# Warm-up products ahead of the first chunk, one stack of queries moved to another queue, expert numbers computed earlier, last products in bank order

### What is the reference?

```python
def _attn_ref(q, k, v, a_re, a_im):          # B, H, S, D = 4, 8, 768, 48
    mag = np.sqrt(a_re * a_re + a_im * a_im)
    scale = np.minimum(mag, 0.999) / (mag + 1e-06)
    a_re_n, a_im_n = (a_re * scale, a_im * scale)
    for t in range(S):
        ar, ai = (a_re_n[:, :, t, :, None], a_im_n[:, :, t, :, None])
        new_re = ar * S_re - ai * S_im
        new_im = ar * S_im + ai * S_re
        kv = np.einsum('bhd,bhe->bhde', k[:, :, t], v[:, :, t])
        S_re, S_im = (new_re + kv, new_im)
        y[:, :, t] = np.einsum('bhd,bhde->bhe', q[:, :, t], S_re)

def _moe_ref(x, w_skip, w_gate, w1, w2):     # x is 3072 x 384, E = 8, F = 1024
    do_compute = x @ w_skip > 0
    xc = x[do_compute]
    logits = xc @ w_gate
    e_idx = np.argmax(logits, axis=1)
    ...                                      # gate_w: softmax weight of the chosen expert
    for e in range(E):
        h = np.maximum(xc[mask] @ w1[e], 0.0)
        y[mask] = gate_w[mask, None] * (h @ w2[e])
    out[do_compute] = xc + y

def _moe2_ref(x, w_in, w_out):               # 384 -> 2048 -> 384
    h = np.maximum(x @ w_in, 0.0)
    return h * h @ w_out
```

### What was edited?

Between the end of the prefixes and the first chunk, TensorE runs 24 products of constants, in six lots, each behind a semaphore of that stretch. The first stack of queries is issued from ScalarE's queue, no longer from SyncE's. In routing, the expert numbers (`eid`) and the number of tiles come ahead of the slots. ScalarE casts the first w1 ahead of its copy of the gates, and VectorE takes its low part only after GpSimd has issued the two gathers of tile 0 (a new increment of `s_rk`). The ten products of constants ahead of the dense layer become three. In the last block of the dense layer the last two steps of `down` go bank by bank, and each bank is copied out when it is done.

```diff
@@ SyncE
             stack_k(0)
-            stack_q(0)
             load(2)
@@ GpSimd
             rows_to(tabi[:, 0:SUB], xg, s_xg)
+            gp.sem_inc(s_rk, 1)
             gp.wait_ge(s_gst, 16)
@@ ScalarE
             squared(2)
+            act.wait_ge(s_qu, 1)
+            for h in range(2):
+                for s in range(2):
+                    act.dma_start(Qt[half(s), 0, h].rearrange("p c t -> p (c t)"), Qu[half(h), s, :]).then_inc(s_qr[0], 16)
...
             act.sem_inc(s_gh, SUB)
+            w1_part(0)
             act.wait_ge(s_gtr, 1)
             act.copy(gateT, bank[6][0:32, 0:P]).then_inc(s_gtc, 1)
             ...
-            w1_part(0)
             x_part(0)
@@ VectorE
             then(dve.tensor_tensor(base_e[:, :], cum_e[:, :], cnt_e[:, :], ALU.subtract))
+            then(dve.tensor_tensor(cmpj[:, :, :], tj[:, :, :], bc(cum_e[:, :], 1, TT), ALU.is_ge))
+            then(dve.tensor_reduce(eidf[:, :], cmpj[:, :, :], AX.X, ALU.add))
+            dve.tensor_scalar(eid[:, :], eidf[:, :], float(E - 1), None, ALU.min).then_inc(s_eid, 1)
+            dve.tensor_scalar(ntile[:, :], cum_e[:, E - 1:E], 1.0, None, ALU.max).then_inc(s_ntile, 1)
             dve.wait_ge(s_rank, 2)
...
             lanes_of(1)
-            (the same four operations)
             for n in range(2, 4):
                 lanes_of(n)
...
-            w1_part(0)
-            x_part(0)
             dve.wait_ge(s_tab, 1)
             for x in hT:
                 dve.memset(x[:, :, SL:SLOT].bitcast(F32), 0.0)
+            dve.wait_ge(s_rk, 5)
+            w1_part(0)
+            x_part(0)
             for n in range(AHEAD):
                 wi_low(n)
-            dve.wait_ge(s_rk, 5)
+            dve.wait_ge(s_rk, 6)
...
-                dve.wait_ge(s_y2, i * GC + GC + RING)
+                if not last:
+                    dve.wait_ge(s_y2, i * GC + GC + RING)
                 for n in range(KC):
+                    if last:
+                        dve.wait_ge(s_y2, i * GC + GC - 1 + n + RING)
                     dve.wait_ge(s_yo[n], i * 16 + 16)
                     dve.tensor_copy(ob[:, n, :], bank[n]).then_inc(s_ob, 1)
@@ TensorE
                 pe.wait_ge(s_zst, 1)
+                pe.wait_ge(s_const, 5)
+                spin(4, 7)
+                pe.wait_ge(s_u, 1)
+                spin(3, 7)
+                pe.wait_ge(s_inv, 1)
+                spin(2, 7)
+                pe.wait_ge(s_kin, 2)
+                spin(3, 7)
+                pe.wait_ge(s_ku, 1)
+                spin(4, 7)
+                pe.wait_ge(s_qu, 1)
+                spin(8, 7)
                 turns(0)
                 scores(0)
...
-            spin(4, 7)
+            spin(2, 7)
             pe.wait_ge(s_lh, 1)
-            spin(6, 7)
+            spin(1, 7)
...
-                down(i, GC - 2)
-                down(i, GC - 1)
+                if not last:
+                    down(i, GC - 2)
+                    down(i, GC - 1)
+                    return
+                for m in range(KC):
+                    for n in (GC - 2, GC - 1):
+                        pe.wait_ge(s_h2l, i * GC + n + 3)
+                        done = three_passes(bank[m], [w[:, n, m * P:(m + 1) * P] for w in wo],
+                                            [h[:, n % RING, :] for h in h2], False, n == GC - 1)
+                    done.then_inc(s_y2, 1)
```

More of the change, by code:

```diff
@@ L1518, in _ @@
             lanes_of(1)
[L1519 to L1522, removed]
             for n in range(2, 4):
@@ L1670, in _, with spin @@
                     square_sums(j * 2 + u, u)
+            def spin(n, b=1):
+                for _ in range(n):
+                    pe.matmul(bank[b][:, 0:P], ident[:, :], causal[:, :], start=True, stop=True)
             pe.wait_ge(s_fl, 3)
@@ L1796, in _ @@
             stage2_read(pe)
-            def spin(n, b=1):
-                for _ in range(n):
-                    pe.matmul(bank[b][:, 0:P], ident[:, :], causal[:, :], start=True, stop=True)
             for n in range(1, 7):
```

### What did one profiled run look like?

How to read it: one execution, slowest core, us unless ns; L and a number is a source line. 1 busy time by engine, 2 the same in 40 slices (tenths; PEclk the granted TensorE clock), 3 DMA queues, 4 the chain that set the end, 5 groups by cost and what they waited for, 6 DMA issues and landing times.

```text
span 921.6 us, 14757 instructions
## 1 busy us (share of the span) xinstructions
PE 799.1 (87%) x4835; PEld 694.0 (75%) x4835; DVE 627.7 (68%) x1107; ACT 475.9 (52%) x801; POOL 109.1 (12%) x154
## 2 busy tenths in 40 slices
PE   3555504989899997799999999999999999999997
PEld 2333304978888896799999988888888888888886
DVE  5999997989999886687888666434444444443433
ACT  8988855776777833455656633333333333332322
POOL 4000002001000001355555500000000000000000
PEclk9995655999999998799999999999999999999999
DMA  8811115687777765978687440200300300000000
GB/s 248 268 23 22 17 21 149 199 239 224 248 246 244 241 204 185 346 279 289 207 273 275 110 64 0 59 11 1 69 1 0 69 1 1 35 1 0 35 1 34
DMA packets 112171, 113.76 MB, mean 123 GB/s; under 512 B 66493, under 2 KB 83670, under 8 KB 111734
## 3 DMA queue, kind: packets, MB, share of 16 engines
q1 hardware_dynamic: 99026, 89.84, 33.2%
q10 hardware_dynamic: 9060, 12.60, 3.9%
q0 software_dynamic: 4032, 10.63, 3.5%
HBM read 73.57 MB, written 17.71 MB: 99 GB/s over the span
## 4 chain that ended last, share of the span: by engine, by line
PE 62%; DVE 2%; DMA 1%; issue 0%; SPq 0%; ACT 0%; POOL 0%; DVEq 0%
PE psD L1831 8%; PE psD L1830 8%; PE psD L1829 8%; PE psT L1829 6%; PE psT L1831 6%; PE psT L1830 6%; PE psS L1830 4%; PE psS L1829 4%; PE psS L1831 4%; PE psY L1831 1%; PE psY L1830 1%; PE psY L1829 1%; DMA xg<-rows,tabi 1%; PE psS L1732 1%; PE psY L1709 0%; PE psX L1741 0%
## 5 line engine op out<-in xcount | busy, mean ns | idle before, releaser
L1629 DVE TENSOR_TENSOR r<-rl 128x512 f32<-128x512 f32 x96 | 66.5, 692 | 133.8 <-ACT rl L1112 133.8
L1112 ACT ACTIVATE rl<-psD 128x512 f32<-128x512 f32 x96 | 57.4, 598 | 189.0 <-PE psD L1831 188.3
L1829 PE MATMUL psD<-xlT_hi,wi_hi 128*128 128x512 f32 x288 | 112.3, 390 | 0.0
L1830 PE MATMUL psD<-xlT_lo,wi_hi 128*128 128x512 f32 x288 | 112.2, 390 | 0.0
L1831 PE MATMUL psD<-xlT_hi,wi_lo 128*128 128x512 f32 x288 | 112.2, 390 | 0.0
L1321 DVE TENSOR_TENSOR h_lo<-r,h_hi 128x512 fp32r<-128x512 f32 x96 | 66.5, 693 | 65.8 <-ACT h_hi L1115 65.8
L1115 ACT CAST h_hi<-r 128x512 fp32r<-128x512 f32 x96 | 59.6, 620 | 74.0 <-DVE r L1629 74.0
L1829 PE MATMUL psT<-h_hi,wo_hi 128*128 128x512 f32 x192 | 74.8, 390 | 0.0
L1830 PE MATMUL psT<-h_lo,wo_hi 128*128 128x512 f32 x192 | 74.8, 390 | 0.0
L1831 PE MATMUL psT<-h_hi,wo_lo 128*128 128x512 f32 x192 | 74.8, 390 | 0.0
L1830 PEld LDWEIGHTS psD<-xlT_lo,wi_hi 128*128 128x128 f32 x288 | 54.1, 188 | 11.2
(11 more groups left out here) (245 smaller groups left out, 2017.0 us busy)
## 6 DMA issues: line engine op xcount, KB each, us to landing
w1r<-in_moe_w SPq DMA_DIRECT2D x9, 1536.0 KB, 7.6
qk<-in_qkh SPq DMA_DIRECT2D x24, 512.0 KB, 4.1
w2r<-in_moe_w SPq DMA_DIRECT2D x8, 1536.0 KB
A<-in_decay SPq DMA_DIRECT2D x16, 576.0 KB, 4.9
Kt<-Ku SPq DMA_DIRECT2D x88, 96.0 KB, 3.3
Qt<-Qu SPq DMA_DIRECT2D x88, 96.0 KB, 2.4
vs<-in_vh SPq DMA_DIRECT2D x24, 256.0 KB, 4.6
rows<-xs ACTq DMA_DIRECT2D x24, 192.0 KB, 3.8
```

The source lines that it names most:

```text
L1112: nc.scalar.activation(rl[:, :], bank[4 + n % 2], ACT.Relu).then_inc(s_rl, 1)
L1629: dve.tensor_tensor(r2[:, n % 2, :], rl[:, :], rl[:, :], ALU.mult).then_inc(s_r2, 1)
L1829: pe.matmul(out, left[0], right[0], start=first, stop=False)
L1830: pe.matmul(out, left[0], right[1], start=False, stop=False)
```

### What were the times without the change?

| what | value |
|---|---|
| median of 3 runs | 926.47 us (923.04 to 934.54) |
| the profiled execution's own time | 924.21 us |
| its span in the profile | 921.6 us |
| its mean granted clock | 0.938 |
| PE busy | 799.1 us (87%) |
| DVE busy | 627.7 us (68%) |
| ACT busy | 475.9 us (52%) |

### Did it help?

Change in run time: -0.55%.

The kernel takes 923.45 us after the change (919.44 to 936.38, 20 runs) and 928.6 us before it on the same chips (923.04 to 939.08, 20 runs). The ratio is 0.9945, with a 95% interval of 0.9924 to 0.9967: 0.55% faster. The profiled execution of after took 921.63 us, its span is 919.9 us and its mean granted clock 0.933.

What follows compares the result with a forecast made beforehand. From 525 us on TensorE was taken as the bound, so over 390 of 922 us stay. The terms, 1.5 + 2.5 + 1 + 0.7 + 0.8 = 6.5 us, gave 920 us, 0.7% less; range 915.5 to 925.

Steps and rivals of the forecast that it cites:

- Start of the chunks: Before the first scores: constants raise TensorE's clock and Qt lands up to 2.52 us sooner, but VectorE binds; 1.5 us less.
- Routing, gathers: Tile 0's gathers land 2 to 2.5 us earlier with w1 and w2 loaded before them; first expert product 2.5 us sooner.
- VectorE's eight low parts: In routing: 3.9 us of work, held until the gathers are issued, finishing at about 374.5 us, before the first expert product.
- Routing, clock: After routing: the clock stays low 5 us more; the shorter gap may save up to 2.5 us, counted as 1.
- Seam to the dense layer: Ten constant pairs (2.23 us) become three; the wait for xlT_lo takes most back, leaving 0.7 us less.
- The end: Two copies of 0.60 us leave the path; bank order adds about 0.5 us waiting for the last h_lo; 0.8 us less.
- The named way to a slower kernel: ScalarE's four issues and earlier loads, colliding with last stores, delay chunks and routing at low clock: 929 us.

### Why the prediction held in its total and failed at the start of the chunks

The change makes the kernel 0.55% faster (928.6 to 923.45 us, ratio 0.9945, 0.9924 to 0.9967). The main cause is in routing: with the experts' numbers computed before the slots, w1 and w2 are loaded before the gathers of tile 0 and no longer beside them. The rows of tile 0 are there 2.2 us after the last gather's record, no longer 5.3 us, and the first expert product comes 7.34 us after the table of token numbers instead of 10.82. That part alone makes the kernel 0.49% faster (0.9951, 0.9916 to 0.9986). With it in place but the loads held beside the gathers again the rows take 4.85 us, the first expert product comes after 11.01 us and the gain is gone (1.0012, 0.998 to 1.0043), some of it by a loss of that kernel's own in tile 0. The forecast was 0.7%, 6.5 us, in five terms:

- **Start of the chunks: 1.5 us less. Wrong in sign.** The forecast said that Qt, issued from ScalarE's queue, lands sooner by up to a row of issues (2.52 us), and that the clock should be up for the scores. The issue did come 1.6 us sooner. But Qt's four DMAs then ran beside Kt's four and beside a load of 512 KB (queries and keys of a later chunk) that had stood behind them. Kt landed 5.8 us after its first issue instead of 4.3, Qt 8.0 instead of 4.4. VectorE, which overwrites Ku and Qu for the next chunk, waited 1.9 and 2.1 us for them instead of 0.4 and 1.4; TensorE idled twice for 2.3 us and its clock was back at 1.2 GHz when the scores began (3.75 us, as before). The first masked scores came 1.6 us later, not 1.5 sooner. The part alone took 929.94 us against 927.39 (1.0015, 0.9985 to 1.0045). The half of it that was right is the warm clock: with the constants but the old queue the scores take 2.02 us and the first masked scores come 0.6 us sooner. Only 0.6 of 1.7 us gets through, since VectorE works up to them in its own order, as the forecast had argued. With the queue moved but that load held until Qt had landed, Qt lands after 5.4 us and Kt still after 5.7: the load is to blame for most of Qt's lateness, and the two stacks side by side for Kt's. The Trainium skill says, on the page "DMA: Bandwidth & Descriptors", in the section "Issuing engines are not separate DMA queues", that DMAs of the scalar, sync and gpsimd engines run on the same 16 DMA engines and interleave, and that a second issuing engine saves only the time that it takes to initiate them. The trace agrees: 1.6 us saved in issuing, 1.5 and 3.6 us lost in landing.
- **Routing, gathers: 2.5 us less. Right in mechanism, too small.** The first expert product comes 7.34 us after the table instead of 10.82, so 3.5 us less. The rows land 2.2 us after the last gather's record instead of 5.3 (3.1 us where 2 to 2.5 were forecast). The forecast also had VectorE's eight low parts held until the gathers were issued and so binding; they began at 371.56 us, 0.3 us into the first gather's record of 1.17 us, were through at 375.3 and bound nothing.
- **Routing, clock: 1 us less. Wrong.** The forecast had the first expert tile bound by TensorE's low clock, and a shorter gap saving part of that. From the first expert product on, the clock was at half for 6.4 us after the change and for 5.2 before, so nothing was saved of it. And the clock alone doesn't bind the tile: with the routing part alone it was full, and the tile still took 11.47 us to the next tile's turns, with waits of 1.44 us for the first ReLU, which stands on ScalarE behind four DMA issues of 5.1 us in all, and of 1.48 us for the next gather. The kernel before took 10.74 us, three others with its routing 10.76, 12.06 and 12.19 us, the change 11.83 us. So 1.1 us are lost between the two traces in place of 1 us gained, which is within that spread. That the clock bound tile 0 was the step that failed.
- **Seam to the dense layer: 0.7 us less. Right, too small by half.** It is 1.56 us. The forecast had the wait for xlT_lo take most of it back; that part was ready by then, and the seven products left out (1.56 us) all came off the path.
- **The end: 0.8 us less. Right.** With the last products in bank order it is 1.40 us less behind the last product, 0.53 us more ahead of it for the wait on the last h_lo (forecast about 0.5): 0.9 us. The two seams alone, the ten products cut to three and the bank order, measured 925.38 against 927.39 us (0.9962, 0.9925 to 0.9999).

In the traces the terms come to +1.6, -3.5, +1.1, -1.6 and -0.9 us, and 0.3 us off the way to the table: 3.6 us less, inside the measured interval (3.1 to 7.1 us of 928.6) but below the 5.15 us of the medians. That rest isn't explained. The trace of the kernel before may be a short one: from the table to the last tile's end it took 149.89 us, in three others with its routing 149.98, 150.68 and 151.39, against 147.51 after the change and 147.10 with the routing part alone.

That the total kept its sign and stayed in the range was in part luck: an overestimate at the start (3.1 us off) and at the clock (2.1 us off) met underestimates at the gathers and the seam (1.9 us). The named way to a slower kernel, that ScalarE's issues and collisions of loads delay the start with the clock still low, is what happened at the start, at 1.6 us; the collision was with the other stack and the next load, not with the last stores.

What stays open: how much the start costs in the total. Its first chunk is as late in three kernels (21.1 us to the first masked scores), but no interval of the two that have it without the routing part leaves out 1; with the load held and the first masked scores as late, the time even leans to fast (0.9977, 0.995 to 1.0003). The traces lean the other way: from the end of the prefixes to the last chunk's logits the three kernels with the moved queue took 216.95, 217.73 and 219.11 us, four with the old queue 213.30 to 215.82 us, one execution each (the profiled 936.69 us of the seams alone left aside, with 217.51). How the later chunks take up a late start wasn't isolated. The change with the first queries back on SyncE's queue wasn't tried.

### What carries over to other kernels?

Moving a DMA to a second queue saved the time of issuing (1.6 us here) and lost more in landing; look at what it then runs beside, and at what used to stand behind it in the old queue. A large load whose address can be known early belongs in a stretch where the DMAs are idle (here 360 to 365 us of the kernel before, at a share of 0.01), ahead of gathers that the next stage waits for, and not beside them. Constants that warm the clock pay only if the real products follow closely: behind them waits of 1.0 and 1.6 us kept the clock, waits of 2.3 and 2.3 us lost it. So check the waits behind them first, and whether another engine binds.

### What did the runs show of the hardware?

- The same two indirect gathers of rows took 2.1 and 2.2 us from the end of the last record to the first use with the weights loaded ahead of them (routing alone, and the whole change), and 4.85 and 5.3 us beside two loads of 1.5 MB each (the loads held, and the kernel before).
- After the constants the clock stayed full through an idle stretch of 1.0 us and another of 1.6 us with 1.1 us of products between them (the constants alone), and it was down when the scores began with 1.7 and 2.3 us (the start of the chunks alone) and with 2.3 and 2.3 us (after), with the same products between. The Trainium skill, on the page "TensorE: Matmul & The Clock Gate", in the section "What's actually happening", calls half rate the default state that activity releases; the windows of after agree: with the constants running from 141.3 us they show 0.50 up to 145 us, 0.87 from 145 to 147 us and 1.00 behind that, and 0.50 again from 153 us, once TensorE had idled.
- An increment of a semaphore that GpSimd makes after two gathers in program order let VectorE go 0.3 us after the record of the first began, 2.2 us before that of the second ended (after).
- ScalarE did the first ReLU of tile 0 1.0 us after the last of its four DMA issues of 768 KB each ended, in the kernel before (issues of 5.8 us), after the change (5.8 us) and with the routing part alone (5.1 us).
